# A linear-attention stage on one core: a new hand-set step order, block scaling moved to VectorE, loads moved in the queue, and the first unit prepared in halves

## The chip, the cores and the metric

One core of one Trainium2 chip runs the whole program. The metric is the device time of one launch in microseconds (us), the median of several runs. Profiles come from one further execution, whose own time is given beside its span.

## The reference, cut to what matters

Three parts follow each other: an attention-like recurrence, a feed-forward layer with a rational activation, and a mixture of eight experts. The change touches the first part only, and the hand-over to the second.

```python
mag = np.sqrt(a_re * a_re + a_im * a_im)
scale = np.minimum(mag, 0.999) / (mag + 1e-06)
a_re_n, a_im_n = (a_re * scale, a_im * scale)
for t in range(S):                      # S = 768, for 4 batches x 8 heads, D = 48
    new_re = ar * S_re - ai * S_im      # ar, ai: a_re_n, a_im_n of step t
    new_im = ar * S_im + ai * S_re
    S_re, S_im = (new_re + k v^T, new_im)
    y[t] = q[t] @ S_re
```

The complex decay is split into its magnitude (a product over time, the "decay") and its angle (the "rotation"). q and k are turned by the accumulated rotation, after which the recurrence has a real decay only and can be done with block matrix products.

## The kernel before, in words

**Units.** The attention part is cut into 8 units (u = 0 to 7) of 4 heads and 768 steps. A unit has three pieces of work, each written once for each engine as a Python generator: `natural(u)` prepares it, `unit(u)` does the blocks along the diagonal, `tail(u)` makes the chunk states and the output. The engines are decoupled: each runs its own instruction list in order and waits on semaphores of the others.

**natural(u)** (VectorE L509, ScalarE L686, TensorE L368). ScalarE squares the two halves of a; VectorE adds them (`square_sum`); ScalarE takes Ln, Exp and a square (`root_square`); VectorE multiplies (`near_one`); ScalarE corrects (`correction`); VectorE makes the inverse magnitude, scales a and w0; ScalarE makes `inverse_sum`; VectorE makes `decay`, and ScalarE copies it (`decay_twice`). Then VectorE forms products of rotations within groups of 6 steps (five complex products, `cmul`) and over the 4 groups of a segment (`group_products`). TensorE transposes the segment products, ScalarE copies them to X0 (`segments_out`), GpSimd does a prefix product over the 32 segments in five doublings (`scan`, L832), TensorE transposes the result back, and VectorE goes on (the SPX copy): it spreads the prefix and turns q and k in two parts (`q_turned`, `k_turned`). TensorE transposes decay (6 groups of 4 steps), q and k (6 each) through two banks, and ScalarE copies each group out (`take_turned`, L741). The decay groups may be copied only once VectorE has done the size-2 scaling of the unit before, because MT is used by both (L725).

**unit(u)** has levels 0 to 16. Levels 0 to 11 are small blocks (block half-sizes 0, 1, 2, 4, 8, 16, each in two halves of the unit): TensorE multiplies 48 blocks, VectorE scales half of k and q in place (`scaled`, tile KQ) once TensorE is through, and picks masked results out of PSUM (COPY_PREDICATED). Levels 12 to 15 are blocks of 32 and 64 steps, again in halves. In the kernel before, the scaling by 64 steps is done by GpSimd (`chunk_scaling`, L848), except in the last unit. The factors (`totals`, tile TOT) are made by GpSimd in six products (L825).

**tail(u)** runs during unit(u+1): TensorE turns k back (`k_natural`, tile KN), ScalarE copies it, TensorE makes five chunk states (c = 0 to 4), VectorE adds them up with their decay (tile states), TensorE makes the output in four pieces (y), ScalarE and VectorE split each piece into a high and a low part (`y_high`, `y_low`).

**The order of the work** is written out by hand. `woven` (L99) runs `unit(u)` level by level, and after each level lets `tail(u-1)` and `natural(u+1)` go on by as many of their own steps (a step ends at each `yield`) as the level's number appears in the tables END_AT (L58) and PREPARE_AT (L55) of that engine. Negative entries are steps of `natural(u+2)` done at level 16 + entry. So the n-th entry of PREPARE_AT is the level after which step n of natural is issued. On VectorE step 2 holds `square_sum`, 4 `near_one`, 6 to 8 the scaling and `decay`, 9 to 13 the products within groups, 14 to 16 the group products, 24 the SPX copy, 26 and 29 `q_turned`, 27 and 30 `k_turned`. On TensorE step 17 transposes the segment products, 18 to 20 turn the decay, 23 turns the prefix back, 26, 27, 30, 31 turn q and k.

**The queues.** All loads are issued by SyncE, in order. In turn u of its loop it waits for the last `y_low` of unit u-1, moves y to DRAM (`move_y`), loads v of unit u, waits for the last `k_turned` of unit u+1, and loads a of unit u+3 and q and k of unit u+2 (L886 to L915). TensorE's own instructions are fetched by a DMA queue as well (the page's queue 8, "instruction").

**Start.** Before natural(0), TensorE, VectorE and GpSimd wait for four small loads of constants (L221), and VectorE clears two banks, PG and EX (L652 to L658). The first unit is prepared with nothing beside it.

Of the kernel before, what the change touches and what calls it, by code (L numbers as in the profile page):

```python
# [9 lines left out]
ALU = mybir.AluOpType  # L10
# [102 lines left out]
def build(nc, io, tables=None):  # L113
# [107 lines left out]
    for eng in (pe, ve, po):  # L221
        eng.wait_ge(L_const.sem, L_const.at("consts"))
    ve.tensor_scalar(small[:, 0:4], small[:, 0:4], -1.0, None, ALU.mult).then_inc(V.sem, V.tick("factors"))
# [3 lines left out]
    with ExitStack() as st:  # L227
# [49 lines left out]
        def rotation(u):  # L277

            return (a_odd[:, :] if u % 2 else entry[:, 0:2 * NAT]).rearrange("p (c n) -> p c n", c=2)

# [69 lines left out]
        def to_scale(u, half, size):  # L350

            lo, n = half * HN, HN // (2 * size)
            tl = tot[size][:, lo // size:(lo + HN) // size].rearrange("p (n u) -> p n u", u=2)[:, :, ::-1]
            kq = KQ[u % 2][:, lo:lo + HN]
            kq = bass.AP(kq.tensor, kq.offset, [list(kq.ap[0]), [2 * size, n], [HU * S + size, 2], [1, size]])
            return kq, tl.unsqueeze(3).broadcast_to([HD2, n, 2, size])

        def tensor_attention():
# [9 lines left out]
            def natural(u):  # L368
                for _ in range(16):
                    yield  # L370
                pe.wait_ge(V.sem, V.at("group_products", u))
                pe.sem_inc(passed, 1)
                for c in range(2):
                    pe.matmul(bank[7][0:HD, c * P:(c + 1) * P], PG[:, c, NGRP, :], ident[:, :],
                              is_transpose=True, start=True, stop=True).then_inc(T.sem, T.tick("segments", u))
                yield
                pe.wait_ge(A.sem, A.at("decay_twice", u))
# [6 lines left out]
                pe.wait_ge(G.sem, G.at("before_segment", u))  # L384
                pe.sem_inc(passed, 1)
                for c in range(2):
                    pe.matmul(bank[7][:, 2 * P + c * HD:2 * P + (c + 1) * HD], EX[:, c, :, :].rearrange("p h s -> p (h s)"),
                              ident[0:HD, 0:HD], is_transpose=True, start=True, stop=True).then_inc(T.sem, T.tick("before_segment", u))
                for _ in range(3):
                    yield  # L390
                for part in range(2):
                    for name in ("q", "k"):
                        pe.wait_ge(V.sem, V.at(name + "_turned", u, part))
                        for i in range(3):
                            turn(u, name, 3 * part + i)
                        yield
                    if part == 0:
                        yield
                        yield
# [31 lines left out]
            def tail(u):  # L431
                kt, qt = KT[u % 2], QT[u % 2]
                if u + 1 < NU:
                    pe.wait_ge(G.sem, G.at("scaled", u, 1, 7))
                else:
                    pe.wait_ge(V.sem, V.at("scaled", u, 1, 7))
# [51 lines left out]
        def vector_attention():  # L488
# [19 lines left out]

            def natural(u):  # L509
# [8 lines left out]
                ve.wait_ge(A.sem, A.at("root_square", u))  # L518
                tt(w3, w0, w3, ALU.mult, "near_one", u)
                yield  # L520
                yield
                ve.wait_ge(A.sem, A.at("correction", u))
                tt(w2, w2, w3, ALU.mult, "inverse_magnitude", u)
# [6 lines left out]
                ve.wait_ge(A.sem, A.at("inverse_sum", u))  # L530
                settle()
                stt(M2[:, :, 0, :], nat(w0), MAX_MAG, nat(w1), ALU.min, ALU.mult, "decay", u)
# [10 lines left out]
                yield  # L543
                for _ in range(len(DIST) + 1):
                    yield
# [28 lines left out]
            def update(u, half, size, li):  # L574
                if half == 0 and size > 2:
                    ve.wait_ge(G.sem, G.at("totals", u, size))
                kq, tl = to_scale(u, half, size)
                tt(kq, kq, tl, ALU.mult, "scaled", u, half, li)
# [7 lines left out]
            def unit(u):  # L586
# [65 lines left out]
            for bk in bank[5:7]:  # L652
                ve.memset(bk[:, :], 0.0).then_inc(V.sem, V.tick())
            ve.memset(PG[:, 0, :, :], 1.0).then_inc(V.sem, V.tick())
            ve.memset(EX[:, 0, :, :], 1.0).then_inc(V.sem, V.tick())
            ve.memset(PG[:, 1, :, :], 0.0).then_inc(V.sem, V.tick())
            ve.memset(EX[:, 1, :, :], 0.0).then_inc(V.sem, V.tick("cleared"))
            settle()  # L658
# [17 lines left out]
        def scalar_attention():  # L676
# [9 lines left out]
            def natural(u):  # L686
# [5 lines left out]
                act(w0, rotation(u)[:, 0, :], ACT.Square, bias=nudge)  # L692
                act(w1, rotation(u)[:, 1, :], ACT.Square, "squares", u)
                yield
                yield
                ac.wait_ge(V.sem, V.at("square_sum", u))
                act(w2, w0, ACT.Ln)
                settle()
                act(w2, w2, ACT.Exp, scale=-0.5)
                settle()  # L700
                act(w3, w2, ACT.Square, "root_square", u)
                yield
                yield
                ac.wait_ge(V.sem, V.at("near_one", u))
                act(w3, w3, ACT.Identity, "correction", u, scale=-0.5, bias=three_halves)
                yield
                yield
                ac.wait_ge(V.sem, V.at("inverse_magnitude", u))
                act(w1, w2, ACT.Ln, scale=EPS_MAG, bias=unit_)
                settle()  # L710
                act(w1, w1, ACT.Exp, "inverse_sum", u, scale=-1.0)
                yield
                yield
                ac.wait_ge(V.sem, V.at("decay", u))
                copy(M2[:, :, 1, :], M2[:, :, 0, :], "decay_twice", u)
# [4 lines left out]
                if u:  # L720
                    ac.wait_ge(G.sem, G.at("before_segment", u - 1))
# [90 lines left out]
        def gpsimd_attention():  # L812
# [19 lines left out]
            def scan(u):  # L832
# [10 lines left out]
                if u:  # L843
                    po.wait_ge(T.sem, T.at("before_segment", u - 1))
# [3 lines left out]
            def chunk_scaling(u):  # L848
                for size, half, runs in large_blocks():
                    if size == 64:  # L850
                        po.wait_ge(T.sem, T.at("blocks", u, runs[-1][0]))
                        po.wait_ge(V.sem, V.at("scaled", u, half, 6))
                        kq, tl = to_scale(u, half, size)
                        tt(kq, kq, tl, ALU.mult, "scaled", u, half, 7)

            scan(0)
            for u in range(NU):
                totals(u)
                if u + 1 < NU:
                    scan(u + 1)  # L860
                    chunk_scaling(u)

        def sync_attention():
# [25 lines left out]
            sp.wait_ge(V.sem, V.at("k_turned", 0, 1))  # L889
            load_a(2)  # L890
            load_qk(1)
            for u in range(NU):
                if u == NU - 1:
                    for j in range(2):
                        sp.wait_ge(V.sem, V.at("split", j))
                        load_piece(j + 2)
                if u:
                    sp.wait_ge(V.sem, V.at("y_low", u - 1, 3))
                    move_y(u - 1)
                    load_v(u)  # L900
# [3 lines left out]
                if u + 1 < NU:  # L904
                    sp.wait_ge(V.sem, V.at("k_turned", u + 1, 1))
                if u + 3 < NU:
                    load_a(u + 3)
                if u + 2 < NU:
                    load_qk(u + 2)
                elif u + 2 == NU:  # L910
# [474 lines left out]
```

## Time and profile before

| | |
|---|---|
| Median of 3 runs | 2763.32 us (2762.49 to 2766.8) |
| Profiled execution, its own time | 2771.15 us |
| Its span | 2769.9 us |
| Mean granted TensorE clock | 0.914 |
| Attention: first level of unit 0 to first level of unit 7 | 73.5 to 678.5 us |
| Feed-forward matmuls begin | 728.8 us |

The span is 1.25 us less than the execution's own time. "Busy" is the time in which an engine executes; the idle time ahead of an instruction is put down to what released it, "issue" when the profile shows nothing that it waited for. In the rows below DVE is VectorE, ACT is ScalarE, POOL is GpSimd, PE is TensorE's matmul and PEclk its granted clock as a share of 2.4 GHz. The matmul records of one matmul in float32 come in pairs, so a small level (48 matmuls) has 96 records.

### The profile page before, as it was taken

The page shows a single profiled execution, that of the slowest core. Times are in us where ns is not written, and L with a number is a line of the kernel's source. Part 1 is how long each engine was busy: PE and PEld are TensorE (multiplying, and loading weights), DVE is VectorE, ACT ScalarE, POOL GpSimd, SP SyncE. Part 2 cuts the span into 40 slices and gives each one's busy share as a digit, 9 for nine tenths or more (in the row PEclk, how much of TensorE's full clock was granted, in tenths as well). Part 3 has the DMA queues.
Part 4 walks back from the last instruction along what each step waited for, and adds up shares of the span by engine and source line. Part 5 has one row for each costly group of instructions (what it writes and reads, how often), then busy time and mean ns, then how long its engine had stood idle before and what let it go on. Part 6 is the DMA issues. An engine that isn't in the chain of part 4 may idle for free.

```text
span 2769.9 us, 50060 instructions
## 1 busy us (share of the span) xinstructions
PE 2436.5 (88%) x22031; PEld 2158.7 (78%) x22031; DVE 1533.8 (55%) x2238; ACT 924.2 (33%) x1493; POOL 476.7 (17%) x429
## 2 busy tenths in 40 slices
PE   2366666666799999999999999999999999999999
PEld 1355555555678888689999999998999999999898
DVE  5788788888698888662344333333333333333332
ACT  3244333443498999721111111112111111111211
POOL 2333423243056666400000000000000000000000
PEclk8666766577799999999999999999999999999999
DMA  2012201211250000100000000000000000000001
GB/s 74 24 37 62 62 21 43 85 46 45 56 177 1 1 1 1 46 24 1 24 23 16 8 24 23 1 24 23 1 23 24 1 23 23 23 1 24 1 12 57
DMA packets 62280, 82.03 MB, mean 30 GB/s; under 512 B 27504, under 2 KB 44144, under 8 KB 62064
## 3 DMA queue, kind: packets, MB, share of 16 engines
q1 hardware_dynamic: 62064, 78.83, 8.8%
q8 instruction: 174, 2.85, 0.4%
q14 instruction: 42, 0.34, 0.0%
HBM read 64.67 MB, written 14.16 MB: 28 GB/s over the span
## 4 chain that ended last, share of the span: by engine, by line
PE 76%; DVE 13%; issue 4%; POOL 4%; ACT 2%; DMA 0%; SPq 0%; DVEq 0%; ACTq 0%; POOLq 0%
PE bank L955 24%; PE bank L957 23%; PE bank L956 23%; DVE W L490 5%; POOL W L818 2%; DVE KQ L490 2%; PE bank L413 1%; POOL X L818 1%; PE bank L426 1%; DVE QK L490 1%; DVE a_odd L490 1%; DVE entry L490 1%; PE bank L364 1%; PE bank L442 1%; DVE states L490 1%
## 5 line engine op out<-in xcount | busy, mean ns | idle before, releaser
L1326 ACT ACTIVATE Hh<-bank 128x512 fp32r<-128x512 f32 x384 | 229.7, 598 | 1307.8 <-PE bank L957 1307.8
L1274 DVE SCALAR_TENSOR_TENSOR Hl<-bank,Hh 128x512 fp32r<-128x512 f32 x384 | 265.5, 692 | 519.8 <-ACT Hh L1326 519.4
L955 PE MATMUL bank<-W2h,Hh 128*128 128x384 f32 x1536 | 514.3, 335 | 0.0
L957 PE MATMUL bank<-W2h,Hl 128*128 128x384 f32 x1536 | 514.1, 335 | 0.0
L956 PE MATMUL bank<-W2l,Hh 128*128 128x384 f32 x1536 | 513.6, 334 | 0.0
L1290 DVE SCALAR_TENSOR_TENSOR acc<-bank,Pw,acc 128x384 f32<-128x384 f32 x336 | 207.6, 618 | 412.8 <-PE bank L957 411.9
L957 PE MATMUL bank<-x_rest,W1l 128*128 128x512 f32 x960 | 374.8, 390 | 0.0
L956 PE MATMUL bank<-x_rest,W1h 128*128 128x512 f32 x960 | 374.6, 390 | 0.0
L955 PE MATMUL bank<-x_rest,W1h 128*128 128x512 f32 x960 | 373.8, 389 | 0.0
L955 PEld LDWEIGHTS bank<-W2h,Hh 128*128 128x128 f32 x1536 | 288.4, 188 | 3.1
L956 PEld LDWEIGHTS bank<-W2l,Hh 128*128 128x128 f32 x1536 | 288.3, 188 | 3.1
L957 PEld LDWEIGHTS bank<-W2h,Hl 128*128 128x128 f32 x1536 | 288.2, 188 | 0.0
L957 PEld LDWEIGHTS bank<-x_rest,W1l 128*128 128x128 f32 x960 | 180.2, 188 | 37.7
L956 PEld LDWEIGHTS bank<-x_rest,W1h 128*128 128x128 f32 x960 | 180.2, 188 | 36.3
L955 PEld LDWEIGHTS bank<-x_rest,W1h 128*128 128x128 f32 x960 | 180.3, 188 | 36.0
L413 PE MATMUL bank<-KQ 96*32 96x32 f32 x9216 | 123.8, 221 | 64.7 <-issue 52.9
L413 PEld LDWEIGHTS bank<-KQ 96*32 96x32 f32 x9216 | 112.3, 134 | 78.4 <-issue 61.1
L1089 POOL TENSOR_TENSOR uq<-uq,ab 128x512 f32<-128x512 f32 x96 | 124.4, 1296 | 159.3 <-ACT uq L1060 107.8
L490 DVE TENSOR_TENSOR KQ<-KQ,TOT 96x1536 f32<-96x1536 f32 x66 | 116.2, 1774 | 35.0 <-PE bank L413 27.1
L1095 POOL TENSOR_TENSOR gl<-p,gh 128x512 fp32r<-128x512 f32 x96 | 124.4, 1296 | 53.2 <-ACT gh L1080 53.2
L955 PE MATMUL bank<-gh,Wo_h 128*128 128x512 f32 x288 | 113.4, 394 | 7.3 <-POOL gl L1095 4.0
L957 PE MATMUL bank<-gh,Wo_l 128*128 128x512 f32 x288 | 112.8, 392 | 0.0
(171 smaller groups left out, 3713.2 us busy)
## 6 DMA issues: line engine op xcount, KB each, us to landing
entry<-in_moe_w SPq DMA_DIRECT2D x32, 768.0 KB, 5.6
x_rest<-x_store SPq DMA_DIRECT2D x10, 768.0 KB, 12.3
entry<-in_q SPq DMA_DIRECT2D x8, 576.0 KB, 6.6
K<-in_k SPq DMA_DIRECT2D x8, 576.0 KB, 7.8
Vs<-in_v SPq DMA_DIRECT2D x8, 576.0 KB, 6.4
x_store<-yh SPq DMA_DIRECT2D x16, 288.0 KB, 3.5
x_store<-yl SPq DMA_DIRECT2D x16, 288.0 KB, 4.6
out<-acc SPq DMA_DIRECT2D x6, 768.0 KB, 3.5
```

Source lines behind the costliest of these rows:

```text
L364: ins = pe.matmul(out[0:HD2, t * P:(t + 1) * P], SOURCE[name][:, 4 * i + t, :, :].rearrange("p c d -> p (c d)"), ident[:, :], is_transpose ...
L413: ins = pe.matmul(out[j * SUB:(j + 1) * SUB, n * SUB:(n + 1) * SUB], kt[:, s0:s0 + SUB], qt[:, s0:s0 + SUB], start=True, stop=True, tile_p ...
L490: ve.tensor_tensor(out, a, b, op).then_inc(V.sem, V.tick(*name))
L818: po.tensor_tensor(out, a, b, op).then_inc(G.sem, G.tick(*name))
L955: pe.matmul(out, ah, bh, start=first, stop=False)
L956: pe.matmul(out, ah, bl, start=False, stop=False)
L957: return pe.matmul(out, al, bh, start=False, stop=last)
L1089: po.tensor_tensor(uq_b[:, f % 2, :], uq_b[:, f % 2, :], ab_b[:, f % 2, :], ALU.mult).then_inc(G.sem, G.tick("q", f))
L1095: po.tensor_tensor(gl_b[:, f % 2, :], p_b[:, f % RING, :], gh_b[:, f % 2, :].bitcast(F32), ALU.subtract).then_inc(G.sem, G.tick("g_low", f))
L1274: ve.scalar_tensor_tensor(out=Hl[hb][:, f, :], in0=bank[f][:, :], scalar=0.0, in1=Hh[hb][:, f, :].bitcast(F32), op0=ALU.max, op1=ALU.subtr ...
L1290: ve.scalar_tensor_tensor(out=row, in0=down_bank(u, n, t)[:, 0:D], scalar=Pw[:, n * PT + t, e:e + 1], in1=row, op0=ALU.mult, op1=ALU.add). ...
L1326: ac.activation(Hh[hb][:, f, :], bank[f][:, :], ACT.Relu).then_inc(A.sem, A.tick("hidden_high", u, n, f))
```

## The change

1. New tables PREPARE_AT and END_AT. On VectorE `near_one` goes from level 2 to 1, `decay` from 4 to 3, the products within groups from levels 4 and 5 to 3, the group products from 5 to 3, the second part of `k_turned` from 8 to 9. On TensorE the segment transposes go from level 6 to 5. The tail's first chunk states go on VectorE from level 4 to 2, the last y piece from level 10 to 11.
2. The scaling by 64 steps is done by VectorE in every unit; `chunk_scaling` is gone from GpSimd, whose loop is now totals(u-1), scan(u).
3. SyncE loads q and k of unit u+1, then a of unit u+2, once `decay` of unit u+1 is made (level 3), ahead of its wait for `y_low`.
4. In unit 0 the magnitudes are worked in two halves of the columns, and VectorE's wait for the constants and its clearing come after the square sums.
5. In unit 0 VectorE does the prefix over the segments.

```diff
-PREPARE_AT = {"PE": (-3, -1, 2, 3, 3, 3, 3, 4, 4, 5, 5, 5, 5, 5, 5, 6, 6, 6, 6, 6, 7, 7, 8, 10, 10, 10, 10, 10, 10, 10, 10),
-              "DVE": (-3, -2, 0, 2, 3, 3, 3, 4, 4, 5, 5, 5, 5, 5, 5, 5, 5, 5, 5, 5, 6, 7, 8, 8, 8, 8, 8, 8, 8, 8, 8),
-              "ACT": (-4, -3, -1, 1, 2, 2, 2, 3, 3, 6, 6, 6, 6, 6, 6, 6, 6, 6, 6, 6, 6, 7, 8, 9, 9, 9, 10, 10, 10, 10, 10)}
-END_AT = {"PE": (3, 3, 5, 6, 6, 7, 9, 10),
-          "DVE": (4, 4, 5, 6, 7, 7, 9, 10),
-          "ACT": (2, 4, 5, 6, 7, 7, 9, 9)}
+PREPARE_AT = {"PE": (-3, -1, 3, 3, 3, 3, 3, 3, 4, 4, 4, 5, 5, 5, 5, 5, 5, 5, 6, 6, 6, 7, 8, 9, 10, 10, 10, 10, 10, 10, 11),
+              "DVE": (-3, -2, 1, 1, 3, 3, 3, 3, 3, 3, 3, 3, 3, 3, 3, 3, 4, 5, 5, 5, 5, 6, 8, 8, 8, 8, 8, 8, 8, 9, 10),
+              "ACT": (-4, -3, -1, 0, 3, 3, 3, 3, 3, 3, 3, 3, 4, 4, 5, 6, 6, 6, 6, 6, 6, 6, 8, 9, 9, 9, 9, 9, 10, 10, 10)}
+END_AT = {"PE": (2, 3, 5, 7, 7, 7, 10, 10),
+          "DVE": (2, 2, 6, 6, 7, 7, 10, 11),
+          "ACT": (2, 3, 5, 8, 8, 8, 10, 10)}
...
+        def parts_of(u):
+
+            n = 2 if u == 0 else 1
+            return [(i, slice(i * NAT // n, (i + 1) * NAT // n)) for i in range(n)]
...
             def natural(u):
...
-                ve.wait_ge(A.sem, A.at("squares", u))
-                stt(w0, w0, LARGE, w1, ALU.min, ALU.add, "square_sum", u)
+                for i, c in parts_of(u):
+                    ve.wait_ge(A.sem, A.at("squares", u, i))
+                    stt(w0[:, c], w0[:, c], LARGE, w1[:, c], ALU.min, ALU.add, "square_sum", u, i)
+                if u == 0:
+                    clear()
...
+                if u == 0:
+                    ve.wait_ge(A.sem, A.at("segments_out", u))
+                    for dist in DIST:
+                        cmul(X0[:, :, :, dist:], X0[:, :, :, 0:NSEG - dist], both(X0[:, 0, :, dist:]), both(X0[:, 1, :, dist:]),
+                             tk1[:, :, :, dist:], tk2[:, :, :, dist:])
+                    copy(EX[:, :, :, 1:].rearrange("p c h s -> p (c h) s"),
+                         X0[:, :, :, 0:NSEG - 1].rearrange("p c h s -> p (c h) s"), "before_segment", u)
...
                 for size, half, runs in large_blocks():
                     li = 6 + (size == 64)
-                    if size == 32 or u == NU - 1:
-                        ve.wait_ge(T.sem, T.at("blocks", u, runs[-1][0]))
-                        ve.wait_ge(V.sem, V.at("scaled", u, half, li - 1))
-                        update(u, half, size, li)
+                    ve.wait_ge(T.sem, T.at("blocks", u, runs[-1][0]))
+                    ve.wait_ge(V.sem, V.at("scaled", u, half, li - 1))
+                    update(u, half, size, li)
                     yield
...
-            def scan(u):
+            for u in range(1, NU):
+                totals(u - 1)
                 po.wait_ge(A.sem, A.at("segments_out", u))
...
-            scan(0)
-            for u in range(NU):
-                totals(u)
-                if u + 1 < NU:
-                    scan(u + 1)
-                    chunk_scaling(u)
+            totals(NU - 1)
...
-            sp.wait_ge(V.sem, V.at("k_turned", 0, 1))
-            load_a(2)
-            load_qk(1)
             for u in range(NU):
                 if u == NU - 1:
                     for j in range(2):
                         sp.wait_ge(V.sem, V.at("split", j))
                         load_piece(j + 2)
+                else:
+                    sp.wait_ge(V.sem, V.at("decay", u + 1, 0))
+                    load_qk(u + 1)
+                if u + 2 < NU:
+                    load_a(u + 2)
                 if u:
                     sp.wait_ge(V.sem, V.at("y_low", u - 1, 3))
                     move_y(u - 1)
```

## Rows read from the trace of the kernel before

**Rows 1.** The page, busy tenths of TensorE in 40 equal slices of the span.

```profile
PE   2366666666799999999999999999999999999999
```

**Rows 2.** Busy time by stretch: stretch, length; PE, PEld, DVE, ACT, POOL busy; PEclk, DMA share, GB/s.

```profile
73.50:158.50 85.00, 38.66 (x1397) 33.05 (x1398) 66.42 (x89) 28.73 (x46) 27.45 (x29) 0.62 0.08 30
418.22:505.74 87.52, 56.05 (x1547) 49.05 (x1537) 73.01 (x101) 34.17 (x57) 27.02 (x30) 0.64 0.17 51
```

**Rows 3.** Waits from 73 to 680 us: us in total, times, longest.

```profile
DVE KQ L490 <- PE bank L413: 52.4, 19, 4.7
...
DVE SPX L496 <- PE bank L387: 27.5, 7, 4.4
```

**Rows 4.** VectorE in order of time, unit 4: start, duration, what, idle before and releaser.

```profile
418.22 2.39 DVE L490 TENSOR_TENSOR KQ<-KQ,MT 96x768 f32<-96x768 f32 x1 [3.77 <-ACT W L678]
...
422.08 0.96 DVE L490 TENSOR_TENSOR KQ<-KQ,MT 96x768 f32<-96x768 f32 x1 [0.98 <-PE bank L413]
...
457.79 0.33 DVE L490 TENSOR_TENSOR PG<-W 128x48 f32<-128x48 f32 x2
...
464.98 2.12 DVE L490 TENSOR_TENSOR KQ<-KQ,TOT 96x1536 f32<-96x1536 f32 x1 [3.94 <-PE bank L413]
...
473.83 0.26 DVE L496 COPY SPX<-bank 128x96 f32<-128x96 f32 x1 [2.75 <-PE bank L387]
...
505.74 2.88 DVE L490 TENSOR_TENSOR KQ<-KQ,MT 96x768 f32<-96x768 f32 x1 [3.27 <-PE bank L413]
```

**Rows 5.** VectorE and ScalarE at the start, in order of time.

```profile
9.07 0.79 DVE L223 TENSOR_SCALAR small<-small 128x4 f32<-128x4 f32 x1 [7.95 <-DMA small<-in_moe_b]
...
11.85 1.36 DVE L493 SCALAR_TENSOR_TENSOR W<-W 128x1152 f32<-128x1152 f32 x1
...
24.90 1.36 DVE L493 SCALAR_TENSOR_TENSOR M<-W 128x1152 f32<-128x1152 f32 x1
...
49.99 0.26 DVE L496 COPY SPX<-bank 128x96 f32<-128x96 f32 x1 [12.53 <-PE bank L387]
...
7.14 1.15 ACT L678 ACTIVATE W<-entry 128x1152 f32<-128x1152 f32 x1
```

**Rows 6.** Groups by form, 0 to 640 us: shapes, count, busy us, mean ns.

```profile
L490 DVE TENSOR_TENSOR KQ<-KQ,TOT 96x1536 f32<-96x1536 f32 x49 | 86.6, 1780 | 28.7 <-PE bank L413 23.0 <-PE bank L426 4.6 <-DVE KQ L490 0.8
...
L490 DVE TENSOR_TENSOR W<-entry 128x384 f32<-128x384 f32 x40 | 20.5, 554 | 0.5
...
L490 DVE TENSOR_TENSOR entry<-W 128x192 f32<-128x192 f32 x40 | 12.6, 354 | 0.7
```

**Rows 7.** GpSimd in order of time: prefix of unit 0, scaling and prefix of unit 4.

```profile
38.87 1.19 POOL L818 TENSOR_TENSOR W<-X 48x248 f32<-48x248 f32 x2 [25.74 <-ACT X L681]
...
413.76 6.04 POOL L818 TENSOR_TENSOR KQ<-KQ,TOT 96x1536 f32<-96x1536 f32 x2 [26.92 <-PE bank L426]
...
459.40 1.73 POOL L818 TENSOR_TENSOR W<-X 48x248 f32<-48x248 f32 x2 [24.69 <-ACT X L681]
...
465.56 2.20 POOL L818 TENSOR_TENSOR X<-W 48x112 f32<-48x112 f32 x2
```

**Rows 8.** TensorE in order of time, unit 4.

```profile
413.86 2.79 PE L426 MATMUL bank<-KQ 96*64 96x64 f32 x24 [0.18 <-ACT AT L681]
...
421.65 1.88 PE L413 MATMUL bank<-KQ 96*32 96x32 f32 x127 [2.51 <-issue]
426.41 1.39 PE L413 MATMUL bank<-KQ 96*32 96x32 f32 x86 [2.88 <-issue]
...
447.88 1.49 PE L452 MATMUL bank<-Vs,KN 128*96 128x48 f32 x8 [2.57 <-DVE states L490]
449.30 1.12 PE L467 MATMUL bank<-AT,Vs 128*48 128x128 f32 x8
...
451.88 0.67 PE L469 MATMUL bank<-KQ,states 96*48 96x128 f32 x4
```

**Rows 9.** Busy time by stretch, columns as in rows 2: at the loads.

```profile
416.00:419.00 3.00, 3.00 (x178) 2.88 (x177) 0.78 (x1) 2.29 (x3) 3.00 (x2) 0.50 1.05 281
```

More of the change, by code:

```diff
@@ L220, in build @@
     ac.add_instruction(mybir.InstLoadActFuncSet(name=nc.get_next_instruction_name(), act_func_set_id=LN_EXP_SET))
-    for eng in (pe, ve, po):
+    for eng in (pe, po):
         eng.wait_ge(L_const.sem, L_const.at("consts"))
-    ve.tensor_scalar(small[:, 0:4], small[:, 0:4], -1.0, None, ALU.mult).then_inc(V.sem, V.tick("factors"))
     with ExitStack() as st:
@@ L279, in rotation, with decay_of, scanned @@
             return (a_odd[:, :] if u % 2 else entry[:, 0:2 * NAT]).rearrange("p (c n) -> p c n", c=2)
+        def parts_of(u):
+            n = 2 if u == 0 else 1
+            return [(i, slice(i * NAT // n, (i + 1) * NAT // n)) for i in range(n)]
+        def decay_of(c):
+            return M2[:, c.start // HD:c.stop // HD, :, :]
+        def scanned(u):
+            return G if u else V
         def four_steps(x, i):
@@ L432, in tail @@
                 kt, qt = KT[u % 2], QT[u % 2]
[L433 to L436 removed]
+                pe.wait_ge(V.sem, V.at("scaled", u, 1, 7))
                 for c in range(NCH - 1):
@@ L507, in cmul, with clear @@
                 settle()
+            def clear():
+                ve.wait_ge(L_const.sem, L_const.at("consts"))
+                ve.tensor_scalar(small[:, 0:4], small[:, 0:4], -1.0, None, ALU.mult).then_inc(V.sem, V.tick("factors"))
+                for bk in bank[5:7]:
+                    ve.memset(bk[:, :], 0.0).then_inc(V.sem, V.tick())
+                ve.memset(PG[:, 0, :, :], 1.0).then_inc(V.sem, V.tick())
+                ve.memset(EX[:, 0, :, :], 1.0).then_inc(V.sem, V.tick())
+                ve.memset(PG[:, 1, :, :], 0.0).then_inc(V.sem, V.tick())
+                ve.memset(EX[:, 1, :, :], 0.0).then_inc(V.sem, V.tick("cleared"))
             def natural(u):
@@ L513, in natural @@
                 yield
[L514 to L515 removed]
+                for i, c in parts_of(u):
[3 more added lines that the diff above has]
+                    clear()
                 yield
                 yield
[L518 to L519 removed]
+                for i, c in parts_of(u):
+                    ve.wait_ge(A.sem, A.at("root_square", u, i))
+                    tt(w3[:, c], w0[:, c], w3[:, c], ALU.mult, "near_one", u, i)
                 yield
                 yield
[L522 to L523 removed]
+                for i, c in parts_of(u):
+                    ve.wait_ge(A.sem, A.at("correction", u, i))
+                    tt(w2[:, c], w2[:, c], w3[:, c], ALU.mult, "inverse_magnitude", u, i)
                 settle()
@@ L529, in natural @@
                 yield
-                ve.wait_ge(A.sem, A.at("inverse_sum", u))
                 settle()
-                stt(M2[:, :, 0, :], nat(w0), MAX_MAG, nat(w1), ALU.min, ALU.mult, "decay", u)
+                for i, c in parts_of(u):
+                    ve.wait_ge(A.sem, A.at("inverse_sum", u, i))
+                    stt(decay_of(c)[:, :, 0, :], nat(w0[:, c]), MAX_MAG, nat(w1[:, c]), ALU.min, ALU.mult, "decay", u, i)
                 yield
@@ L691, in natural @@
                     ac.wait_ge(V.sem, V.at("k_turned", u - 1, 1))
-                act(w0, rotation(u)[:, 0, :], ACT.Square, bias=nudge)
-                act(w1, rotation(u)[:, 1, :], ACT.Square, "squares", u)
+                for i, c in parts_of(u):
+                    act(w0[:, c], rotation(u)[:, 0, c], ACT.Square, bias=nudge)
+                    act(w1[:, c], rotation(u)[:, 1, c], ACT.Square, "squares", u, i)
                 yield
                 yield
-                ac.wait_ge(V.sem, V.at("square_sum", u))
@@ L697, in natural @@
[L697 to L701, printed above, removed]
+                for i, c in parts_of(u):
+                    ac.wait_ge(V.sem, V.at("square_sum", u, i))
+                    act(w2[:, c], w0[:, c], ACT.Ln)
+                    settle()
+                    act(w2[:, c], w2[:, c], ACT.Exp, scale=-0.5)
+                    settle()
+                    act(w3[:, c], w2[:, c], ACT.Square, "root_square", u, i)
@@ L702, in natural @@
                 yield
                 yield
-                ac.wait_ge(V.sem, V.at("near_one", u))
-                act(w3, w3, ACT.Identity, "correction", u, scale=-0.5, bias=three_halves)
+                for i, c in parts_of(u):
+                    ac.wait_ge(V.sem, V.at("near_one", u, i))
+                    act(w3[:, c], w3[:, c], ACT.Identity, "correction", u, i, scale=-0.5, bias=three_halves)
                 yield
                 yield
-                ac.wait_ge(V.sem, V.at("inverse_magnitude", u))
@@ L709, in natural @@
-                act(w1, w2, ACT.Ln, scale=EPS_MAG, bias=unit_)
-                settle()
-                act(w1, w1, ACT.Exp, "inverse_sum", u, scale=-1.0)
+                for i, c in parts_of(u):
+                    ac.wait_ge(V.sem, V.at("inverse_magnitude", u, i))
+                    act(w1[:, c], w2[:, c], ACT.Ln, scale=EPS_MAG, bias=unit_)
+                    settle()
+                    act(w1[:, c], w1[:, c], ACT.Exp, "inverse_sum", u, i, scale=-1.0)
                 yield
                 yield
-                ac.wait_ge(V.sem, V.at("decay", u))
@@ L715, in natural @@
-                copy(M2[:, :, 1, :], M2[:, :, 0, :], "decay_twice", u)
+                for i, c in parts_of(u):
+                    ac.wait_ge(V.sem, V.at("decay", u, i))
+                    copy(decay_of(c)[:, :, 1, :], decay_of(c)[:, :, 0, :], "decay_twice", u, i)
                 yield
@@ L842, in scan @@
                     settle()
-                if u:
-                    po.wait_ge(T.sem, T.at("before_segment", u - 1))
+                po.wait_ge(T.sem, T.at("before_segment", u - 1))
                 po.tensor_copy(EX[:, :, :, 1:].rearrange("p c h s -> p (c h) s"),
                                X0[:, :, :, 0:NSEG - 1].rearrange("p c h s -> p (c h) s")).then_inc(G.sem, G.tick("before_segment", u))
[L848 to L854, printed above, removed]
-            scan(0)
-            for u in range(NU):
-                totals(u)
-                if u + 1 < NU:
-                    scan(u + 1)
-                    chunk_scaling(u)
+            totals(NU - 1)
         def sync_attention():
```

33 lines of the change are left out of this document (9 added, 24 removed).

## The prediction

> **What bounds the kernel now.** I read the page's busy slices first. TensorE is full from about 690 us on [rows 1], and nothing of the change lies there: an attention part that ends earlier by x us ends the kernel earlier by x. Before that no engine is full, so the stretches of the units come next: a unit takes 85 to 89 us, VectorE is busy for 73.0 of 87.5 us in unit 4, TensorE for 56, at a granted clock of 0.64, between its levels 1.2 and 2.4 GHz [rows 2]. VectorE is thus nearest to the bound, and what counts is why it idles. The waits say: 52.4 us in 19 waits for the small blocks of TensorE and 27.5 us in 7 waits for the prefix [rows 3]. VectorE's own order of time says where, in unit 4: 3.77 us ahead of level 0, 0.98 at level 1, 3.94 at level 7, 2.75 at SPX, 3.27 ahead of the next level 0 [rows 4]. The other units look alike: seven units, about 3 us ahead of level 0 and 7.6 us at level 7 and SPX together (52.4 + 27.5 us less what lies at levels 0 and 1).
>
> **The sum is made against the profiled execution**, 2771.15 us, of which the span is 2769.9; that is 7.8 us above the median of 2763.32, so I carry the difference over to the median. A measurement of this kernel tells about 0.2% (5.5 us) from no change.
>
> **Start, magnitudes.** Before, the squares end at 8.29 us, but VectorE clears from 9.07 to 11.85, and decay ends at 26.26 [rows 5]. After, a half of 576 columns costs VectorE about 0.75 us (line through 0.354 us for 192 and 0.554 for 384 columns [rows 6]: 0.154 + 0.00104 per column) and ScalarE some 0.65 (from 1.15 for 1152 [rows 5]). Square sums end at 9.3, the clearing of 2.8 us at 12.1, while ScalarE does its six half-instructions of Ln, Exp, Square from 8.5 to 12.4. near_one ends at 13.5, correction and inverse magnitude in halves at 14.9, three whole products of 1.3 at 18.8, decay at 20.3. Gain 5.9 us. The constants must be there by 9.3; they were at 9.07.
>
> **Start, prefix.** On GpSimd it took from 38.87 to SPX at 49.99, 11.1 us, 0.7 of it the way through TensorE [rows 5, 7]. On VectorE: ten products over 2 x (248+240+224+192+128) columns and ten sums over half as many; 3096 x 0.00104 + 20 x 0.154 = 6.3 us, and 0.4 for the copy. Gain about 4 us. VectorE had nothing else to do there, so no work is displaced. Sum of the start: **10 us** (8 to 11).
>
> **Scaling by 64 on VectorE.** It adds two instructions of 1.78 us, pitch 1.7 [rows 6], in seven units: 3.4 us each. Against that, GpSimd's pair of 6.04 us is gone [rows 7], which ran beside level 0: that scaling took 2.39 and 2.88 us with it [rows 4] and 0.96 for the same form without (the next row), 1.4 to 1.9 too much. Where it lies: each half may start when its 64-blocks are done, 2.79 us per half of TensorE [rows 8]. Two halves and block 0 (1.4) end 7.0 us after the level-12 scaling; VectorE has 1.7 (level 13), 3.4 (new) and 1.35 (square sum) to do, with a wait of about 1.1, so it reaches level 0 at 7.6. Most fills the 3 us wait ahead of level 0. Cost **+1.0 us** per unit; 0 if the wait covers it all, 3.4 if none. The tail's wait for the last scaling moves from GpSimd's end (419.8) to about 418, so it isn't late.
>
> **Loads.** TensorE stops inside its block stream, 2.51 and 2.88 us with the releaser "issue", and its pauses come after 127 or so matmul records [rows 8], while all 16 DMA engines are full (share 1.05 [rows 9]). No data is missing then; I take it that its instructions, fetched by DMA, wait behind move_y, v, a, q and k. VectorE pays: from level 0 to level 1 in 3.86 us where the work is 1.4 [rows 4]. After, only move_y and v (1.15 MB of 3.5) stand at the border of units; a, q and k come at decay's making, where VectorE has 11 us of group products that wait for nobody. q is needed some 30 us later. v's load comes 2 us later with y_low, TensorE's use of it earlier by about 5; it has some 5 us left. I take 2.0 us per unit off (0 to 3), the slowed level-0 scaling included. The Trainium skill (Runtime: NRT & Kernel Launch, Instruction fetch mechanics) says that instructions are refilled in blocks of 256 and that in straight-line code this is hidden by the issue rate. By that the loads' new place would be worth nothing; the pauses of 2.5 us speak against it.
>
> **Steps placed anew.** Call g the end of the group products (458.1). Before, level 0 to g took 39.9 us, g to SPX 15.7 [rows 4]. The prefix is GpSimd's: from 459.40 and with both ways 14.4 us, against 11.1 in unit 0 [rows 7]; a product pair that meets a scaling takes 2.20 us. After, levels 4 and 5 (2.2 us each) and the later states (1.5) come behind g, under the prefix. But VectorE doesn't then run free: ScalarE may copy decay out only after level 5 (g + 4.0); four more turnings at 0.8 us, block 7 (1.4, as at 426.41) and the last chunk state (1.49) end at g + 10.2, where VectorE is at 8.4. Then y0 and y1 (3.1 us for a piece of four chunks, from 449.30 to 452.55, and 1.6) and block 8 give waits of about 1.1, 0.7 and 0.6 [rows 8]. SPX comes at g + 18.5. GpSimd's chain, meeting four scalings instead of two, gives about g + 18, so both are equally late. Level 0 to SPX was 55.6; now 39.9 less 5.9 moved gives 34.0, and with 18.5 it is 52.5: 3.1 less. Of it I count 2.6, since ScalarE's correction now stands behind the copies of KN and AT and may cost 0.5; bounds are 0 and 6.7, the two whole waits. GpSimd's slower prefix costs 0.7 where it decides. Its queue loses the 64-scaling, so totals are free earlier.
>
> **Sum.** Per unit -2.6 + 0.7 - 2.0 + 1.0 = -2.9, rounded -3.0; seven intervals give -21, the start -10: -31. 2771.15 - 31 = 2740; on the median 2763.3 - 31.3 = **2732 us**. The last unit has no natural beside it; its tail steps change by one level only, and the hand-over costs nothing, because the weight pieces are still asked for at the last k_turned.
>
> **Rivals.**
> A, waits vanish more fully. If VectorE becomes the bound, a unit takes 73.0 + 3.4 - 1.4 = 75 us of work and 3 of waits, 8.4 less than the mean of 86.4 (605 us over seven): -59 - 10, 2694 us. For it: 13.7 us of idle time per unit with nothing but hand-set order behind it. Against: the turn of decay behind level 5. Chance 0.15.
> B, the waits only move. GpSimd's prefix is met by every two-input instruction of VectorE and grows; SPX is no earlier from level 0 than before. Then only the start remains: 2753 us. The Trainium skill (SBUF — State Buffer, Summary: rules for kernel authors) says that of two such instructions the second fully blocks. Chance 0.15.
> C, instruction pauses have nothing to do with loads. The 2.0 falls to 1.0 (the slowed scaling alone): 2732 + 7 = 2739. This is the skill's fetch rule turned on this kernel. Chance 0.12.
> D, **slower**: VectorE is full where the scaling lands, and the waits at levels 7 and SPX come back as waits for the last chunk state, y and correction. The 3.4 us then come on top: +24 - 10, 2777 us. It decides once the waits behind g exceed 8 us per unit. For it: VectorE is the busiest engine and gets more work. Against: it idled just there. Chance 0.10.
> E, the change doesn't do what it says: loads at decay delay q_turned or v beyond the 5 us left, eating the start's gain, 2763 us. Chance 0.05.
> My forecast has 0.43, with a range of its own from 2718 to 2746.
>
> **Numbers.** Range **2700 to 2760**: it leaves out D, half of A and part of E. Faster by over 0.2% are the forecast, A, B and C nearly whole: 0.82; within 0.2%: 0.07; slower: 0.11.
>
> **What would show it.** SPX of unit 0 at 40 us instead of 50, level 0 of unit 0 at 63.5. Units of 83.5 us. No "issue" pause of over 2 us at levels 0 to 2, the scaling of level 0 at 0.96 us. VectorE's wait for the prefix gone or under 1 us, waits at states and yl of 1 to 3 us instead. It is wrong if units take 86 us or more, if SPX still waits 3 us, or if TensorE pauses as long with the loads elsewhere.

## The result and the profile after

The changed kernel takes 2733.16 us (median of 4, 2731.36 to 2735.41) against 2765.06 for the kernel before in the same comparison: ratio 0.9875, 95% interval 0.986 to 0.989. That is 32 us or 1.2% faster, clear of the 0.2% that can be told apart. The quotient of the two medians is 0.9885; the recorded ratio, 0.9875, is used from here on; both lie inside its interval. The forecast was 2732. The profiled span fell from 2769.9 to 2734.1, by 35.8 us: the profiled execution of the kernel before lay 6 us above its median, that of the changed kernel 2.

VectorE's order of time at the start, answering to [rows 5]:

```profile
7.26 0.76 DVE L493 SCALAR_TENSOR_TENSOR W<-W 128x576 f32<-128x576 f32 x1 [6.13 <-ACT W L697]
...
12.29 1.34 DVE L490 TENSOR_TENSOR W<-W 128x576 f32<-128x576 f32 x2
...
19.21 1.43 DVE L493 SCALAR_TENSOR_TENSOR M<-W 128x576 f32<-128x576 f32 x2
...
33.19 0.73 DVE L490 TENSOR_TENSOR W<-X 48x248 f32<-48x248 f32 x2 [1.36 <-ACT X L700]
...
39.72 0.26 DVE L496 COPY SPX<-bank 128x96 f32<-128x96 f32 x1 [0.48 <-PE bank L390]
```

The clearing fills the time until near_one (12.29); decay ends at 20.64 instead of 26.26; the prefix runs on VectorE from 33.19 and SPX comes at 39.72 instead of 49.99.

VectorE in unit 4, answering to [rows 4] (level 0 at 391.45, next at 475.50):

```profile
389.78 1.75 DVE L490 TENSOR_TENSOR KQ<-KQ,TOT 96x1536 f32<-96x1536 f32 x1 [0.66 <-PE bank L429]
391.45 0.95 DVE L490 TENSOR_TENSOR KQ<-KQ,MT 96x768 f32<-96x768 f32 x1
...
394.05 0.96 DVE L490 TENSOR_TENSOR KQ<-KQ,MT 96x768 f32<-96x768 f32 x1 [1.15 <-PE bank L416]
...
423.84 0.33 DVE L490 TENSOR_TENSOR PG<-W 128x48 f32<-128x48 f32 x2
...
434.56 0.35 DVE L490 TENSOR_TENSOR states<-states,bank 96x192 f32<-96x192 f32 x1 [1.85 <-PE bank L452]
...
443.15 0.26 DVE L496 COPY SPX<-bank 128x96 f32<-128x96 f32 x1 [2.75 <-PE bank L390]
```

The scaling by 64 (389.78) stands where VectorE waited 3.77 us, and level 0 takes 0.95 us instead of 2.39. The wait at level 7 is gone; a smaller one stands at the last chunk state. The wait ahead of SPX is still 2.75 us.

GpSimd in unit 4, answering to [rows 7]:

```profile
425.45 3.11 POOL L842 TENSOR_TENSOR W<-X 48x248 f32<-48x248 f32 x2 [21.34 <-ACT X L700]
428.64 2.30 POOL L842 TENSOR_TENSOR X<-W 48x124 f32<-48x124 f32 x2
...
433.50 1.19 POOL L842 TENSOR_TENSOR W<-X 48x224 f32<-48x224 f32 x2
434.76 2.31 POOL L842 TENSOR_TENSOR X<-W 48x112 f32<-48x112 f32 x2
...
438.37 2.12 POOL L842 TENSOR_TENSOR X<-W 48x96 f32<-48x96 f32 x2
```

Four pairs of the prefix, not two, now take 2.1 to 3.1 us where pairs of their kind took 0.7 to 1.2 in unit 0 before: they meet VectorE's scalings. The prefix takes 17.1 us instead of 13.8 in this unit, and SPX comes that much later after the group products. TensorE's row for the way back says who is waited for:

```profile
442.70 0.42 PE L390 MATMUL bank<-ident,EX 48*128 48x48 f32 x2 [4.69 <-POOL EX L869]
```

The waits of VectorE from 63 to 643 us, answering to [rows 3]. The wait for the prefix was 27.5 us in 7 times, the one for the small blocks (L416, L413 before) 52.4 in 19:

```profile
DVE SPX L496 <- PE bank L390: 24.7, 7, 4.8
...
DVE KQ L490 <- PE bank L416: 12.9, 7, 3.9
...
DVE KQ L490 <- PE bank L429: 9.1, 10, 1.7
```

Taking the starts of level 0, level 1, the end of the group products (g) and SPX in every unit gives the table that the rest uses: means over seven units in us (level 0 to 1: units 0 to 6; idle: all VectorE waits between the first and the last level 0, in total). Kernels with u_ undo one part of the changed kernel, those with b_ do one part alone on the kernel before, and s_prefix undoes half of the start. n_load, n_dma, p_short and better are the changed kernel with something left out or moved. The next section has them all. One of the five executions of u_tables took 7424 us and is counted as slow, for a reason that nothing here shows; all others of this document are fast ones, and without it that median would be 2739.7 instead of 2740.0.

| kernel | SPX of unit 0 | level 0 to 1 | level 0 to g | g to SPX | SPX to level 0 | unit | VectorE idle |
|---|---|---|---|---|---|---|---|
| before | 49.99 | 4.10 | 39.97 | 15.86 | 30.60 | 86.43 | 97.0 |
| changed | 39.72 | 2.85 | 32.54 | 18.98 | 31.30 | 82.81 | 56.0 |
| u_loads | 40.24 | 3.44 | 34.17 | 18.98 | 30.87 | 84.01 | 65.7 |
| u_scale | 40.49 | 3.01 | 32.77 | 19.02 | 30.48 | 82.27 | 66.1 |
| u_tables | 41.09 | 2.00 | 37.38 | 15.79 | 31.03 | 84.21 | 65.0 |
| u_start | 51.48 | 2.95 | 32.71 | 19.05 | 30.78 | 82.55 | 54.9 |
| b_loads | 52.12 | 2.90 | 38.52 | 15.87 | 30.14 | 84.54 | 82.4 |
| b_tables | 51.82 | 3.85 | 34.75 | 19.01 | 30.43 | 84.20 | 79.8 |
| b_scale | 52.35 | 2.89 | 38.90 | 15.83 | 30.84 | 85.58 | 75.5 |
| n_load | 40.44 | 2.67 | 32.30 | 19.02 | 30.90 | 82.22 | 51.5 |
| n_dma | 40.20 | 2.41 | 32.14 | 19.00 | 30.50 | 81.64 | 48.0 |
| p_short | 40.66 | 3.24 | 32.98 | 15.60 | 30.86 | 79.45 | 33.5 |
| better | 40.83 | 3.02 | 32.80 | 20.51 | 31.22 | 84.53 | 66.4 |
| s_prefix | 45.33 | 2.86 | 32.50 | 18.98 | 30.85 | 82.33 | 52.9 |

Start -10.3, seven units at -3.62 = -25.3: -35.6 of the 35.8 us; the last unit and the hand-over give nothing. By the medians, which are 4 us closer together than these two traces, a unit gains 3.1 us. SPX of unit 0 varies between executions of one start, from 39.72 to 41.09 in the new one and from 49.99 to 52.35 in the old: the constants come later, at 9.07 in the kernel before and at 10.79 in b_scale.

### The profile page after: what moved, and what is told of

Same layout as the page of the kernel before. It is cut to its first block, busy times and chain, and to the rows that moved or that the text cites. A ratio compares the mean times of both kernels' runs of the same rounds, so it can differ in the third digit from the quotient of the medians.

```text
span 2734.1 us, 50078 instructions
## 1 busy us (share of the span) xinstructions
PE 2431.2 (89%) x22031; PEld 2156.4 (79%) x22031; DVE 1552.8 (57%) x2277; ACT 923.7 (34%) x1502; POOL 428.2 (16%) x394
## 3 DMA queue, kind: packets, MB, share of 16 engines
q8 instruction: 174, 2.85, 0.4%
## 4 chain that ended last, share of the span: by engine, by line
PE 78%; DVE 12%; POOL 5%; issue 3%; ACT 2%; DMA 0%; SPq 0%; DVEq 0%; ACTq 0%; POOLq 0%
PE bank L962 24%; PE bank L964 24%; PE bank L963 24%; DVE W L490 4%; DVE KQ L490 2%; POOL W L842 2%; POOL X L842 2%; PE bank L416 2%; PE bank L429 1%; DVE QK L490 1%; DVE entry L490 1%; PE bank L367 1%; DVE a_odd L490 1%; PE bank L442 1%; PE bank L452 1%
## 5 line engine op out<-in xcount | busy, mean ns | idle before, releaser
L416 PE MATMUL bank<-KQ 96*32 96x32 f32 x9216 | 132.1, 230 | 42.0 <-issue 31.2
L416 PEld LDWEIGHTS bank<-KQ 96*32 96x32 f32 x9216 | 120.9, 143 | 58.0 <-issue 39.4
L490 DVE TENSOR_TENSOR KQ<-KQ,TOT 96x1536 f32<-96x1536 f32 x80 | 140.4, 1764 | 15.7 <-PE bank L429 11.8
```

Of the source, the lines that this page charges most:

```text
L416: ins = pe.matmul(out[j * SUB:(j + 1) * SUB, n * SUB:(n + 1) * SUB], kt[:, s0:s0 + SUB], qt[:, s0:s0 + SUB], start=True, stop=True, tile_p ...
L490: ve.tensor_tensor(out, a, b, op).then_inc(V.sem, V.tick(*name))
```

## The experiments

Each ratio is against the kernel before on the same chip (median 2768 to 2770 us there); the changed kernel's is 0.9875. A distance from the changed kernel is the difference of two ratios. Each has an interval of 3 to 6 us to either side, so such a distance is known to some 6 us, and the smaller ones below lean on the traces.

**One part undone: SyncE's old order (u_loads).** The loop of loads is that of the kernel before.

```diff
+            sp.wait_ge(V.sem, V.at("k_turned", 0, 1))
+            load_a(2)
+            load_qk(1)
...
-                    sp.wait_ge(V.sem, V.at("decay", u + 1, 0))
-                    load_qk(u + 1)
-                if u + 2 < NU:
-                    load_a(u + 2)
...
+                if u + 1 < NU:
                     sp.wait_ge(V.sem, V.at("k_turned", u + 1, 1))
+                if u + 3 < NU:
+                    load_a(u + 3)
+                if u + 2 < NU:
+                    load_qk(u + 2)
```

> The changed kernel with SyncE's old order alone: a, q and k asked for at the last k_turned, behind move_y and v. Theory (TensorE's instruction fetches wait behind the data loads): the pauses 'issue' at levels 0 to 2 come back to 2.5 to 5 us in each unit, level 0 to level 1 of VectorE grows from a mean of 2.85 us to about 4, and the kernel is 7 to 14 us slower than the changed one (ratio to the kernel before 0.990 to 0.993). Rival (the fetch is hidden in straight-line code and the pauses have another cause): pauses and time stay within 2 us of the changed kernel (0.987 to 0.988).

2744.02 us, ratio 0.9917 (0.9901 to 0.9933): 12 us slower than the changed kernel. TensorE's order of time at the border of units 3 and 4:

```profile
402.22 1.82 PE L416 MATMUL bank<-KQ 96*32 96x32 f32 x117 [3.46 <-issue]
```

In the changed kernel the same place shows:

```profile
393.61 1.23 PE L416 MATMUL bank<-KQ 96*32 96x32 f32 x117 [1.41 <-issue]
```

The loads' place is worth what the theory said, but the signs are weaker: pauses of over 2.4 us come back in six of the eight units (up to 4.3 us), those of units 1 and 6 stay at 1.2 and 1.7, and level 0 to level 1 takes 3.44 us, not 4. Of the 8.4 us that the seven units take longer in the trace, 4 lie there. At the chunk states VectorE waits 20.3 instead of 9.3 us, and the waits for the prefix and the large blocks shrink by 5.

**One part undone: scaling by 64 on GpSimd (u_scale).** After each prefix GpSimd scales both halves; VectorE leaves them out.

```diff
+                for size, half, runs in large_blocks():
+                    if size == 64:
+                        po.wait_ge(T.sem, T.at("blocks", u - 1, runs[-1][0]))
+                        po.wait_ge(V.sem, V.at("scaled", u - 1, half, 6))
+                        kq, tl = to_scale(u - 1, half, size)
+                        tt(kq, kq, tl, ALU.mult, "scaled", u - 1, half, 7)
```

> The changed kernel with the scaling by 64 steps back on GpSimd, behind its prefix. Theory (the scaling is nearly free on VectorE, +1 us, and GpSimd's pair slows VectorE's level 0 by 1.4 us): VectorE's level-0 scaling takes 1.4 to 2.9 us again instead of 0.96, from SPX to the next level 0 takes 0 to 1 us less, and the kernel is within -4 to +5 us of the changed one (ratio 0.986 to 0.990). Rival 1 (VectorE is the bound, 3.4 us per unit cost it all): 15 to 24 us faster (0.979 to 0.982). Rival 2 (the move is what makes the change fast): over 10 us slower (0.991 or more).

2733.82 us, 0.9878 (0.9857 to 0.9898): no difference that can be told. SPX to level 0 is 0.8 us shorter, and level 0 of units 1 to 7 takes 1.05 to 3.04 us instead of 0.95. Gain and price cancel; both rivals fall.

**One part undone: the old tables (u_tables)** (PREPARE_AT and END_AT of the kernel before).

> The changed kernel with the two old tables of steps, everything else as changed. Theory (the order is worth 2 to 3 us per unit by giving VectorE levels 4 and 5 to do under the prefix): the wait at level 7 (3 to 4 us) and the wait for the prefix (3 to 4.5 us) are both back, level 0 to SPX is about 54 to 55 us, and the kernel is 14 to 24 us slower than the changed one (ratio 0.993 to 0.996). Rival (the other parts carry the gain): within 5 us of the changed one (0.986 to 0.989).

2740.0 us, 0.9897 (0.9879 to 0.9915): only 6 us slower by the medians, and the trace's units give 1.4 x 7 = 10. The expectation was too high; the result lies between it and the rival. Both waits are back (32.7 us in 15 waits, 24.9 in 7), but level 0 to 1 fell to 2.0 us: probably because the old order has TensorE turn k back at level 3, not 2; no run shows that by itself.

**One part undone: the start (u_start).**

```diff
-            n = 2 if u == 0 else 1
+            n = 1
...
-                if u == 0:
-                    clear()
...
+            clear()
+            settle()
             preparing = [natural(u) for u in range(NU)]
```

with unit 0's prefix on GpSimd.

> The changed kernel with the first unit prepared as before: constants and clearing first, magnitudes in one piece, prefix on GpSimd. Theory: SPX of unit 0 at 50 us, later units unchanged, 10 us slower than the changed kernel (ratio 0.991). Rival (the start is partly hidden, for instance by loads that unit 0 or 1 then waits for): less than 6 us slower (0.9895 or less).

2744.45 us, 0.9913 (0.9897 to 0.9929): 10.5 us slower, as expected, and level 0 of unit 7 is 10 us later in the trace: the start shows at the end.

**The prefix alone back on GpSimd (s_prefix)** in unit 0, halves kept.

> The changed kernel with the first unit's prefix back on GpSimd, magnitudes in halves kept. Theory: SPX of unit 0 at 43.5 to 44.5 us instead of 39.7, 4 us slower than the changed kernel (ratio 0.989). Rival (VectorE's prefix saves less, as its small instructions wait for each other): under 2 us slower (0.988).

2737.68 us, 0.9892 (0.9875 to 0.9909), 4.7 us by the ratios, which alone is no clear difference. SPX comes at 45.33, after a wait of 12.51 us, later than expected by 1 us; so much later, at 13.26 instead of 12.29, near_one starts in this execution. So the start's 10.5 us are about 4.7 for the prefix and 6 for the magnitudes.

**One part done alone on the kernel before: the loads (b_loads).**

> The kernel before with SyncE's new order alone (q and k of the next unit and a of the one after asked for when decay is made). Theory: the pauses of TensorE at levels 0 to 2 fall from 2.5 to 5.6 us to 1 to 2, level 0 to level 1 from a mean of 4.1 to about 3, 7 to 14 us faster (ratio 0.995 to 0.9975). Rival: pauses as before, time within 2 us (1.000).

2756.94 us, 0.9959 (0.9947 to 0.9972): 11 us faster. But pauses at levels 0 to 2 of 1.1 to 3.9 us stay.

**Done alone: the tables (b_tables).**

> The kernel before with the two new tables of steps alone. Theory (steps are worth 1.7 us per unit when undone from the changed kernel, and the late loads stop TensorE in the blocks that the new order needs early): level 0 to SPX falls from 55.8 to 53 to 54 us with 19.0 us from group products to SPX, waits at the chunk states come up, 8 to 20 us faster than before (ratio 0.993 to 0.997). Rival (the order pays only together with the new place of the loads): within 5 us (0.998 to 1.002).

2755.36 us, 0.9958 (0.9941 to 0.9974): 12 us faster. g to SPX is 19.0 as in the changed kernel, and waits at the chunk states (17.8 us) take back part of it.

**Done alone: scaling by 64 on VectorE (b_scale)** (the conditions `size == 32 or u == NU - 1` and GpSimd's `chunk_scaling` taken out).

> The kernel before with the scaling by 64 steps on VectorE alone. Theory (it fills the 3 us wait ahead of level 0): level-0 scaling at 0.96 us, SPX to level 0 up by 0 to 1 us, level 0 to group products down by 1 to 2, 0 to 7 us faster than before (ratio 0.9975 to 1.000). Rival (VectorE is the bound and each unit pays 3.4 us): 15 to 24 us slower (1.005 to 1.009).

2766.85 us, 0.9994 (0.9982 to 1.0007): nothing that can be told. VectorE as a bound that pays 3.4 us per unit is excluded.

Three parts done alone and the start undone: loads 11, tables 12, scaling 2, start 10.5, 35 us in all, against 34.6 for the whole (0.0125 x 2768). With all four undone it is 12, 6, -1 and 10.5, 27 us. The close fit of the first sum is thus partly a choice; with some 6 us on each term both agree with the whole.

**Are the pauses fetches behind data?** First the changed kernel without later loads (n_load; q, k and v loaded once, a for two units; later units work on what lies there):

```diff
-                    load_qk(u + 1)
-                if u + 2 < NU:
-                    load_a(u + 2)
...
                     move_y(u - 1)
-                    load_v(u)
```

> The changed kernel without any load of q, k and v after the first unit's and of a after the second's (later units work on what lies in the buffers; y is still moved out). Only move_y is left at the border of units. Theory (pauses are instruction fetches behind data): pauses of TensorE at levels 0 to 2 under 1.4 us, level 0 to level 1 near the 1.34 us of unit 0, 5 to 12 us faster than the changed kernel (ratio 0.983 to 0.986). Rival: pauses of 1.2 to 4 us stay where they are, time within 2 us (0.987).

2731.38 us, 0.9866 (0.9851 to 0.9881): 2.5 us faster, which can't be told from none. Pauses of 1.1 to 2.0 us stay at most borders, and of 3.5 and 4.7 at units 5 and 7, where x tiles and weight pieces are still loaded. Then without moving y between the units either (n_dma):

```diff
+                if u == 1:
+                    move_y(0)
+                    move_y(1)
...
+            for u in range(2, NU - 1):
+                move_y(u)
```

> As the run without loads, and y isn't moved out either between units 2 and 7 (the moves of units 2 to 6 are made once at the end, from the last unit's buffer), so that no data transfer stands at the borders ahead of units 3, 4 and 6. Theory (all pauses at levels 0 to 2 are fetches behind data): there the pauses of 1.1 to 2.0 us that the run without loads kept fall under 0.4 us and level 0 to level 1 is 1.4 us as in unit 0. Rival (a fetch of the next instructions costs TensorE 1 to 2 us in these dense blocks by itself, and data only makes it longer): pauses of 1.0 to 1.7 us and level 0 to level 1 of 2.4 us stay. Time within -8 and +2 us of the run without loads.

Its total, 2749.3 us (0.9935), says nothing here: six moves stand at the end, ahead of the tiles of x. The stretch ahead of its unit 4 (columns as in rows 2) has a DMA share of 0.01:

```profile
384.00:394.00 10.00, 5.92 (x304) 5.64 (x308) 9.01 (x8) 8.56 (x12) 0.00 (x0) 0.94 0.01 3
```

and TensorE pauses in it all the same:

```profile
392.88 1.82 PE L416 MATMUL bank<-KQ 96*32 96x32 f32 x117 [2.10 <-issue]
```

So pauses of 1 to 2.4 us are there with next to no data transfer. That they are fetches the traces show in another way. Queue 8 ("instruction") moves 174 packets of 16 KB in a run, one for some 253 of TensorE's 44062 matmuls and weight loads, and between one such pause and the next there are 127 or 128 matmul records or a multiple of that, within a few (254, 507, 1014). All 14 traces together have 283 pauses of over 0.9 us with the releaser "issue" between 60 and 690 us, and in every one TensorE starts again 1.2 to 1.6 us after a packet of that queue has ended. In n_dma the packet of the pause ahead of 392.88 starts at 390.51, 0.3 us before the pause begins, and takes 0.96 us. It is the only one of any queue that starts from 390.5 to 391.5 us (queue: packets, MB, share of 16 engines):

```profile
q8 instruction: 1, 0.02, 6.0%
```

In the kernel before, the longest pause runs from 506.29 to 511.93. From 506.3 to 509.7 us 983 packets of data start and none of queue 8; its packet starts at 509.77 and takes 0.96 us, as long as the one above (the second row is of 509.7 to 510.8 us):

```profile
511.93 2.02 PE L413 MATMUL bank<-KQ 96*32 96x32 f32 x127 [5.64 <-issue]
...
q8 instruction: 1, 0.02, 5.5%
```

So my theory holds for the length, and data makes the fetch begin late, not run slower: with the DMA engines idle in the 5 us ahead, such a pause is 1.5 us in the mean and 2.8 at most, and its packet takes 1.06; with a share of over 0.3 the pause is 2.8 in the mean and up to 5.6, and the packet takes 1.07. Why a fetch isn't in time even with idle queues stays open.

**What sets SPX? (p_short)** Three of the five doublings of the prefix on GpSimd, units 1 to 7; distances 8 and 16 are left out.

```diff
-                for dist in DIST:
+                for dist in DIST[:3]:
```

> The changed kernel with GpSimd's prefix cut to three of its five doublings in units 1 to 7 (the prefix over distances 8 and 16 is left out). Theory (in the changed kernel the prefix alone sets SPX, VectorE has room of 2.75 us and more): group products to SPX falls from 19.0 to 16 us or less, the wait ahead of SPX goes, 15 to 24 us faster (ratio 0.979 to 0.982). Rival (TensorE's chain of decay turning, chunk state and y sets SPX nearly as late, as the prediction had it): under 7 us faster (0.985 or more).

2711.8 us, 0.9794 (0.9781 to 0.9808): 22 us faster. g to SPX fell from 19.0 to 15.6 and the waits for it from 24.7 to 4.6 us. GpSimd's prefix alone set SPX; the chain of TensorE and VectorE would have been done 3.4 us earlier. The trace of the changed kernel says the same: in units 1 to 7 TensorE sits idle for 4.6 to 7.9 us ahead of the transpose of the prefix, released by GpSimd.

**Can the wait be filled? (better)** Step 24 and later one level on: in PREPARE_AT, VectorE's run of 8s behind step 23 becomes 9s, and TensorE's step 23 goes from 8 to 9.

> The changed kernel with the SPX copy and all steps behind it one level later (9 instead of 8) on VectorE, and TensorE's transpose of the prefix at level 9, so that level 9's scaling and COPY_PREDICATED (2.25 us) lie under the prefix. Theory (the wait ahead of SPX is room): 10 to 16 us faster than the changed kernel (ratio 0.982 to 0.984). Rival (VectorE's scaling beside the prefix makes GpSimd slower by what it fills, 1.4 us each, or TensorE is then late with block 9): within 4 us (0.986 to 0.989).

2741.23 us, 0.9906 (0.9892 to 0.9921): 8.6 us slower. GpSimd in its unit 4:

```profile
442.67 2.79 POOL L842 TENSOR_TENSOR W<-X 48x224 f32<-48x224 f32 x2
```

This pair took 1.19 us in the changed kernel; it met one more scaling. VectorE filled 2.25 us per unit and the prefix grew by 1.5. The waits ahead of SPX did fall, from 24.7 to 16.1 us in seven units, but behind SPX nothing was won (31.2 us, with 17.7 us of waits for the 32 and 64 blocks instead of 9.1). Most of the idle time was no room.

## Why the prediction was right, and where its steps missed

- **Start**, forecast 10 us (5.9 + 4): shown, 10.5 us by the undoing, with the ends of square sums, near_one, decay and SPX within 0.4 us of the forecast times.
- **Scaling by 64**, forecast +1.0 us per unit, against which the faster level 0 counted 1.0 under the loads: shown, +0.7 from SPX to level 0 in the changed kernel, and no net effect alone (-1.6 us of 2768) or undone.
- **Loads**, forecast -2.0 per unit with that interference, so -1.0 for their place alone (rival C splits it so): 11 to 12 us alone and undone, -1.6 per unit. That term was too small. I also counted 1.15 of 3.5 MB as left at the border; y and v are 1.7 of 4.0 MB. The reason was half right: the pauses are fetches, and data delays them, but I took 1.4 us from level 0 to level 1 for what is left without it. With the DMA idle (n_dma, units 3, 4 and 6) it was 2.4 to 2.6 us. It is no fixed floor: with the old tables (u_tables) it was 1.9 to 2.35 in units 1 to 6, and in b_scale 1.5 to 2.0 in four units, presumably as it depends on where in the blocks a fetch falls due. The sign "no pause of over 2 us" failed too: 3.98 us stayed in unit 5, where the first x tile is loaded, and 3.41 in unit 7, where weight pieces are. Rival C, that pauses have nothing to do with loads, falls with u_loads and b_loads. The rule of the Trainium skill that it drew on (Runtime: NRT & Kernel Launch, Instruction fetch mechanics), by which fetching is hidden in straight-line code, doesn't hold for these matmuls: TensorE waits for it at a DMA share of 0.01.
- **Steps**, forecast -1.9 per unit net: 12 us alone (1.7 per unit), 6 to 10 when undone (0.9 to 1.4). The size is near or too large, and the inside was wrong. I had two chains end together at g + 18.5. TensorE's was over-sized: y0 and y1 took 2.6 us, not 4.7, because TensorE was granted 2.4 GHz in that stretch (first row, the changed kernel), and 1.2 in the stretch from which I had taken the durations (second row, the kernel before; columns as in rows 2). Ahead of the first row TensorE had idled for 0.70 us at most since 424.31, ahead of the second for 4.34 and 2.57 us since 436. The chain ended at g + 15.6 at the latest. GpSimd's was under-sized, 18 for a measured 19.0: five scalings came behind g, not four, and its first pair, of 3.11 us, lay beside two of them. I wrote that a wait ahead of SPX of 3 us would prove me wrong, and expected under 1 us: it was 2.75 to 4.8. That sign of the mechanism failed. That g to SPX came out at 19.0 for 18.5 all the same is luck: one chain was too long by 3 us, the other too short by 1, and the later one counts.

```profile
434.00:437.00 3.00, 3.00 (x53) 2.76 (x51) 2.40 (x3) 0.59 (x1) 2.92 (x4) 1.00 0.00 0
```

```profile
449.00:453.00 4.00, 3.55 (x31) 3.00 (x30) 3.86 (x10) 0.00 (x0) 0.00 (x0) 0.50 0.00 0
```

- **The total**: -3.0 per unit forecast, -3.6 in the trace, -3.1 by the medians. That it fits so well is partly luck: the loads gave 4 us more in all than their own term, the steps 2 to 7 us less than theirs. Of VectorE's idle time 41 us went, 24 of them (7 x 3.4) by new work.
- **Rival A** (VectorE bound) didn't come: 8 us per unit still idle. **B**: GpSimd did grow as said there, by 3 us per unit, but g came 7.4 us earlier. The Trainium skill (SBUF — State Buffer, Summary: rules for kernel authors) has a VectorE instruction with two SBUF inputs and a GpSimd one that reads SBUF exclude each other, the second blocking until the first ends; here pairs that took 0.7 to 1.2 us alone take 2.1 to 3.1 beside scalings of 1.75 to 1.84, which agrees. **D** needed over 8 us of waits per unit behind g: there were 4 to 5 ahead of SPX and 5.6 to 6.6 up to the next level 0 in units 1 to 6, and 7.8 and 8.5 in unit 0 alone.

## What to carry to other kernels

Before filling an engine's wait, ask whether what it waits for runs on a unit that the filling slows: 2.25 us of work per unit cost the prefix 1.5, and the kernel 8.6 us. A move of work between engines (here a scaling) that ends an interference can still be worth nothing, alone or in the whole: what it frees and what it costs may cancel. Measure it alone. Put loads under a long chain of one engine, not at a border where the densest instruction stream begins.

## What the hardware showed that I had not expected

TensorE stops for 1.0 to 2.4 us inside a dense run of small matmuls, at a DMA share of 0.01, until 1.2 to 1.6 us after a packet of its instruction queue has ended; the pauses lie 127 matmul records, or a multiple, apart. Large loads make them up to 5.6 us, as the packet starts behind the data; moved away, they still leave the first figure.
